# Three schedules of an attention stage rewritten as alternating even and odd steps, with the phase rounding done on VectorE

## The diff under test

ScalarE, VectorE and TensorE get two step programs each, `even` and `odd`, in place of one `step`. The order of functions on ScalarE is Sin, Sqrt, Exp in an even step and Exp, Ln, Sin in an odd one; before it was Exp, Sin, Sqrt in an even step and Ln, Exp, Sin in an odd one. The rounding of a phase to whole turns was an Identity with a large bias on ScalarE and one instruction on VectorE; now it is two instructions on VectorE. `onward` of a tile is done one step later, `factors` of two tiles stand together in the even step and go to the bank Y, the transposed rows are taken up one step later, and the logits of two tiles are made and copied out together, in the bank TK. The magnitude chain of a half is spread over four steps, and its seed is kept in `seed` instead of `turn`.

```diff
             def squares(h):
                 wait(act, a_in[h % 2], (h // 2 + 1) * 32)
-                wait(act, s["mag_ok"], h - 1)
+                wait(act, s["rden_ok"], h - 1)
...
             def absolute(h):
-                wait(act, s["phi_sum"], 2 * h - 2)
-                nc.scalar.activation(part(turn, h), part(are, h), ACT.Abs).then_inc(s["abs_re_ok"], 1)
+                wait(act, s["mag_ok"], h + 1)
+                nc.scalar.activation(part(seed, h), part(are, h), ACT.Abs).then_inc(s["abs_re_ok"], 1)
...
-            def rounded(n):
-                wait(act, s["phi_sum"], n + 1)
-                wait(act, s["phase_ok"], n)
-                phi = PH[:, 0:DM].rearrange("p (h d) -> p h d", d=D)
-                nc.scalar.activation(whole[:], phi, ACT.Identity, bias=big[:]).then_inc(s["whole_ok"], 1)
...
             def steps_out(n):
-                wait(act, s["f_ok"], n + 1)
+                wait(act, s["f_ok"], min(n + n % 2 + 1, NT))
                 wait(act, s["s_ok"], n - 3)
-                nc.scalar.activation(heads(fac, n % B), LX[0:C2, 0:H * FACTORS].rearrange("c (h r) -> c h r", r=FACTORS), ACT.Exp).then_inc(s["fac_ok"], 1)
+                nc.scalar.activation(heads(fac, n % B), Y[0:C2, (n + 1) % 2 * H * FACTORS:((n + 1) % 2 + 1) * H * FACTORS].rearrange("c (h r) -> c h r", r=FACTORS), ACT.Exp).then_inc(s["fac_ok"], 1)
...
             def logits_out(n):
-                wait(act, s["lg_ok"], n + 1)
-                nc.scalar.activation(lg[:, n, :], PH[:, 0:2 * E], ACT.Copy).then_inc(s["lg_out"], 1)
-            def step(n):
...
             def reduced(n):
-                wait(dve, s["whole_ok"], n + 1)
+                wait(dve, s["phi_sum"], n + 1)
+                wait(dve, s["phase_ok"], n)
                 wait(dve, s["trig_ok"], 2 * n - 6)
                 phi = PH[:, 0:DM].rearrange("p (h d) -> p h d", d=D)
-                nc.vector.scalar_tensor_tensor(out=heads(phase, n % B), in0=whole[:], scalar=ROUND, in1=phi,
-                                               op0=ALU.subtract, op1=ALU.subtract).then_inc(s["phase_ok"], 1)
+                nc.vector.tensor_scalar(whole[:], phi, ROUND, ROUND, ALU.add, ALU.subtract).then_inc(s["whole_ok"], 1)
+                wait(dve, s["whole_ok"], n + 1)
+                nc.vector.tensor_tensor(heads(phase, n % B), whole[:], phi, ALU.subtract).then_inc(s["phase_ok"], 1)
...
             def factors(n):
-                wait(pe, s["tail_ok"], n + 1)
+                wait(pe, s["lm_ok"], n // 2 + 1)
+                wait(pe, s["fac_ok"], n - (n + 1) % 2)
+                wait(pe, s["y_out"], n - 2 + n % 2)
                 for j in range(H):
                     x = lm[:, n % B * H + j].rearrange("p c d -> p (c d)")
-                    ins = nc.tensor.matmul(LX[0:C2, j * FACTORS:(j + 1) * FACTORS], x, cuts, start=True, stop=True)
+                    at = ((n + 1) % 2 * H + j) * FACTORS
+                    ins = nc.tensor.matmul(Y[0:C2, at:at + FACTORS], x, cuts, start=True, stop=True)
                 ins.then_inc(s["f_ok"], 1)
...
             def logits(n):
-                wait(pe, s["xt_out"], n + 1)
-                for c in range(KD):
-                    ins = nc.tensor.matmul(PH[:, 0:2 * E], xT[:, n % 2, c * P:(c + 1) * P], wg[:, c, :], start=(c == 0), stop=(c == KD - 1))
+                wait(pe, s["xt_out"], n + 2)
+                wait(pe, s["k_ev"], min(2 * n + 8, 2 * NT))
+                for i in range(2):
+                    for c in range(KD):
+                        ins = nc.tensor.matmul(TK[:, i * 2 * E:(i + 1) * 2 * E], xT[:, (n + i) % 2, c * P:(c + 1) * P], wg[:, c, :],
+                                               start=(c == 0), stop=(c == KD - 1))
                 ins.then_inc(s["lg_ok"], 1)
```

More of the change, by code:

```diff
@@ L141, in attention @@
         mark = sb("mark", [1, 1])
-        tiny, quarter, soft, big = (sb(n, [P, 1]) for n in ("tiny", "quarter", "soft", "big"))
+        tiny, quarter, soft = (sb(n, [P, 1]) for n in ("tiny", "quarter", "soft"))
         TQ, TK, SC, Y, PH, LX = (bank(n) for n in ("TQ", "TK", "SC", "Y", "PH", "LX"))
@@ L175, in part, with half @@
             return t[:, hf * BH // 2:(hf + 1) * BH // 2]
[L177 to L183, removed]
+        def half(h):
+            return h if h < HALVES else None
         def load_a(sp, h):
@@ L212, in _ @@
             load_qk(sp, 0)
-            sp.wait_ge(s["zeroed"], 8)
+            sp.wait_ge(s["zeroed"], 7)
             load_v(sp, 0)
@@ L238, in step @@
                     load_qk(sp, n + 1 + B)
[L239 to L243, removed]
+                h = half((n + 3) // 2 + 2)
+                if n % 2 == 1 and h is not None:
+                    sp.wait_ge(s["flip_ok"], h - 1)
+                    sp.wait_ge(s["ratio_ok"], h - 1)
+                    load_a(sp, h)
             sp.wait_ge(s["q_nat"], 1)
@@ L314, in seed_turn @@
                 wait(act, s["den_log"], h + 1)
-                nc.scalar.activation(part(turn, h), part(turn, h), ACT.Exp, scale=-1.0).then_inc(s["seed_ok"], 1)
+                nc.scalar.activation(part(seed, h), part(seed, h), ACT.Exp, scale=-1.0).then_inc(s["seed_ok"], 1)
             def angle(h):
@@ L375, in x_rows @@
                 wait(act, s["xt_ok"], n + 1)
-                wait(act, s["lg_ok"], n - 1)
+                wait(act, s["lg_ok"], n // 2)
                 nc.scalar.activation(xT[:, n % 2], PH[:, 0:DM], ACT.Copy).then_inc(s["xt_out"], 1)
             def logits_out(n):
-                wait(act, s["lg_ok"], n + 1)
-                nc.scalar.activation(lg[:, n, :], PH[:, 0:2 * E], ACT.Copy).then_inc(s["lg_out"], 1)
-            def step(n):
+                wait(act, s["lg_ok"], n // 2 + 1)
+                nc.scalar.activation(lg[:, n:n + 2, :], TK[:, 0:4 * E].rearrange("p (i e) -> p i e", e=2 * E), ACT.Copy).then_inc(s["lg_out"], 1)
+            def even(n):
                 m = n + 2 if n + 2 < NT else None
-                live, done = n < NT, n - 1 if 1 <= n <= NT else None
-                first, second = early(n), late(n)
-                if live:
+                e = n + 1 if n + 1 < NT else None
+                root, seeded = half(n // 2 + 3), half(n // 2 + 2)
+                if n < NT:
                     turned_q(n, 0)
                     turned_k(n, 0)
[L390 to L399, removed]
+                if 2 <= n <= NT + 1:
[3 more added lines that the diff above has]
+                if n < NT:
                     turned_q(n, 1)
@@ L402, in step @@
                 if m is not None:
-                    rounded(m)
-                if first is not None:
-                    squares(first)
+                    nc.scalar.preload_act_table(ACT.Sin)
+                    cos_sin(m)
+                if 1 <= n <= NT:
+                    y_rows(n - 1)
+                if n == 0:
+                    nc.scalar.preload_act_table(ACT.Sqrt)
+                    magnitude(2)
+                    absolute(2)
+                if root is not None:
+                    nc.scalar.preload_act_table(ACT.Sqrt)
+                    magnitude(root)
@@ L406, in step @@
+                if n == 0:
+                    nc.scalar.preload_act_table(ACT.Ln)
+                    logs(2)
+                if e is not None:
+                    nc.scalar.preload_act_table(ACT.Exp)
+                    onward_out(e)
+                if seeded is not None:
+                    seed_turn(seeded)
                 if m is not None:
-                    onward_out(m)
-                if first is not None:
-                    absolute(first)
+                    decays(m)
+                if e is not None:
+                    steps_out(e)
@@ new lines, in odd @@
+            def odd(n):
+                m = n + 2 if n + 2 < NT else None
+                e = n + 1 if n + 1 < NT else None
+                logged, angled = half((n + 5) // 2), half((n + 3) // 2)
+                if n < NT:
+                    turned_q(n, 0)
+                    turned_k(n, 0)
+                if e is not None:
+                    nc.scalar.preload_act_table(ACT.Exp)
+                    onward_out(e)
+                if 2 <= n <= NT + 1:
+                    x_rows(n - 2)
+                if m is not None:
+                    decays(m)
+                if n < NT:
+                    turned_q(n, 1)
+                    turned_k(n, 1)
+                if logged is not None:
+                    nc.scalar.preload_act_table(ACT.Ln)
+                    logs(logged)
+                if m is not None:
+                    nc.scalar.preload_act_table(ACT.Sin)
+                if 1 <= n <= NT:
+                    y_rows(n - 1)
+                if angled is not None:
+                    angle(angled)
+                if m is not None:
+                    cos_sin(m)
+                if 3 <= n:
+                    logits_out(n - 3)
@@ L424, in _ @@
             nc.scalar.preload_act_table(ACT.Sqrt)
-            act.wait_ge(s["zeroed"], 4)
```

(155 more changed lines are left out.)

39 lines of the change are left out of this document (6 added, 33 removed).

## The program it belongs to

```python
# attention, for each batch b (4), head h (8), channel (48), time t (768)
mag = np.sqrt(a_re * a_re + a_im * a_im)
scale = np.minimum(mag, 0.999) / (mag + 1e-06)
a_re_n, a_im_n = (a_re * scale, a_im * scale)
for t in range(S):
    new_re = ar * S_re - ai * S_im
    new_im = ar * S_im + ai * S_re
    S_re, S_im = (new_re + k[t] (x) v[t], new_im)
    y[:, :, t] = np.einsum('bhd,bhde->bhe', q[:, :, t], S_re)
# then: logits = x @ w_gate; the best expert e; gate * sigmoid(x @ w_output_gate) * relu(x @ w1[e]) @ w2[e]
# then: np.maximum(np.maximum(x @ w1, x @ w2), x @ w3) @ w_out
```

## Baseline

| | before |
|---|---|
| time, median of 3 (lowest to highest) | 1247.47 us (1246.11 to 1250.42) |
| the profiled execution: its time, its span | 1246.37 us, 1244.6 us |
| PE, PEld busy | 1082.9 us (87%), 930.1 us (75%) |
| DVE, ACT, POOL busy | 594.3 us (48%), 564.1 us (45%), 176.1 us (14%) |
| mean granted TensorE clock | 0.862 of full speed |
| `ysb`<-`Y`, the row of each step that closes a tile | 24 times, first at 82.1 us, last at 592.7 us |

### Profiler output for the unedited kernel

The page is one execution under the profiler, slowest core; times in us unless marked ns, Lnnn a source line. Parts: engine busy times, 40 slices in busy tenths (PEclk is TensorE's granted clock), DMA queues, the critical chain, the costliest instruction groups (busy, mean ns, idle before and its releaser), DMA issues. The chain is left out here.

```text
span 1244.6 us, 26148 instructions
## 1 busy us (share of the span) xinstructions
PE 1082.9 (87%) x10480; PEld 930.1 (75%) x10481; DVE 594.3 (48%) x965; ACT 564.1 (45%) x883; POOL 176.1 (14%) x145
## 2 busy tenths in 40 slices
PE   5767777677777868879899999999989999999997
PEld 3545555556556656657699999999988888888887
DVE  6566455555654654724555556565564121222220
ACT  6666566566466466441144455544453222222211
POOL 2210110101011010110230000000001222222222
PEclk9777767767767666865899999999999999999999
DMA  7421331332223322110643321321100000000000
GB/s 153 96 58 34 76 68 39 66 63 52 59 57 66 60 46 51 22 37 15 240 180 122 121 97 42 121 101 47 56 1 1 26 1 26 19 7 26 7 20 26
DMA packets 172043, 74.80 MB, mean 60 GB/s; under 512 B 152864, under 2 KB 165280, under 8 KB 171936
## 3 DMA queue, kind: packets, MB, share of 16 engines
q1 hardware_dynamic: 168864, 63.87, 20.2%
q0 software_dynamic: 3072, 9.44, 2.3%
HBM read 63.86 MB, written 9.44 MB: 59 GB/s over the span
## 5 line engine op out<-in xcount | busy, mean ns | idle before, releaser
L1104 PE MATMUL B<-xT,W 128*128 x1488 | 173.0, 277 | 2.5 <-issue 2.4
L1104 PEld LDWEIGHTS B<-xT,W 128*128 128x128 f32 x1488 | 170.7, 193 | 2.9 <-issue 2.9
L1026 DVE TENSOR_TENSOR W2l<-W,W2h 128x768 fp32r<-128x768 f32 x124 | 113.2, 955 | 37.4 <-ACT W2h L926 37.0
L1294 PE MATMUL L<-zT,high 128*128 128x512 f32 x324 | 126.8, 391 | 2.6 <-DVE low L1250 2.6
L1294 PE MATMUL L<-zT,low 128*128 128x512 f32 x324 | 126.7, 391 | 0.0
L1294 PE MATMUL L<-zT_low,high 128*128 128x512 f32 x324 | 126.6, 391 | 0.0
L926 ACT ACTIVATE W2h<-W 128x768 fp32r x124 | 104.6, 847 | 34.2 <-PE B L1122 31.8
L724 PEld LDWEIGHTS KV<-vblk,k3n 64*96 64x96 f32 x768 | 86.4, 196 | 37.5 <-issue 37.5
L724 PE MATMUL KV<-vblk,k3n 64*96 64x96 f32 x768 | 95.2, 286 | 1.2 <-DVE M L589 1.1
L750 PE MATMUL PH<-mats,ysb 128*128 128x128 f32 x72 | 21.3, 432 | 81.5 <-ACT ysb L372 81.5
L1202 POOL TENSOR_TENSOR h_low<-h_full,hz 128x512 fp32r<-128x512 f32 x36 | 46.4, 1289 | 314.0 <-ACT hz L1235 314.0
(11 more groups left out here) (182 smaller groups left out, 2124.0 us busy)
## 6 DMA issues: line engine op xcount, KB each, us to landing
W<-in_moe_w SPq DMA_DIRECT2D x16, 1536.0 KB
are<-in_a_re SPq DMA_DIRECT2D x12, 384.0 KB, 4.6
aim<-in_a_im SPq DMA_DIRECT2D x12, 384.0 KB, 5.2
qin<-in_q SPq DMA_DIRECT2D x24, 192.0 KB, 3.2
kin<-in_k SPq DMA_DIRECT2D x24, 192.0 KB, 3.5
vin<-in_v SPq DMA_DIRECT2D x24, 192.0 KB, 2.8
vblk<-in_v SPq DMA_DIRECT2D x96, 48.0 KB, 2.4
attention_rows<-ysb SPq DMA_DIRECT2D x24, 192.0 KB, 2.0
```

What stands on the lines that cost most here:

```text
L1026: nc.vector.tensor_tensor(W2l[:, g], w2raw[:, bass.ds(base + g * GC, GC)], W2h[:, g], ALU.subtract).then_inc(s["w2_low_ok"], 1)
L1104: ins = nc.tensor.matmul(banks[2 * p + half][:, j % 4 * P:(j % 4 + 1) * P], W1[:, w, c * FF + j * P:c * FF + (j + 1) * P], xf[:, bass.ds(x ...
L1294: ins = nc.tensor.matmul(out_, stationary(a_, c), moving(b_, c), start=(c == 0 and k == 0), stop=(c == count - 1 and k == 2))
```

## Timing with the edit

New time over old: 0.931, so faster.

The changed kernel takes 1166.91 us (median of 4, 1155.74 to 1179.44) beside 1248.95 us before (1246.11 to 1251.97). The ratio is 0.931, with a 95% interval of 0.924 to 0.939: faster by 6.9%, about 86 us (the medians differ by 82 us). The profiled execution is the slowest of the four, at 1179.44 us, and the ratio leaves it out.

A forecast was written before the change was run, and what follows sets the result against it. No engine was held saturated; ScalarE's busy time plus exposed waits, as hub of round trips to TensorE, set the attention step. 1247 - 45 (ScalarE work) - 17 (waits) = 1185 us, range 1140 to 1235 us.

The forecast's parts named there:

- work taken off ScalarE: ScalarE in the attention: fewer table loads and no rounding there save 1.9 us a step, 45 us in 24 steps.
- Four table loads instead of six: ScalarE, per two steps: saves 1.28 us a step if a load of the table already there is left out.
- The rounding, 0.58 us a step or 14 us: Phase rounding leaves ScalarE, saving 0.58 us a step; VectorE, not the hub, gets about 0.55 us a step more.
- ScalarE's busy time plus its waits as the length of a step: Attention step of 23.5 us: ScalarE, hub of round trips to TensorE, works 14.0 us and idles 9.5 us.
- The waits, "a tenth" or 17 us: ScalarE's waits for four TensorE results, 7.5 us a step: a tenth counted as net gain, 0.7 us a step.
- TensorE lay close behind: Attention: TensorE's 17.7 us of work a step at this clock limits what ScalarE's waits, up to 180 us, can give.
- The chain feared in the odd step: Scores, masks, rounding, sin, cos: 5 us or more in 12 odd steps costs 60 us, giving about 1262 us.

## Looking back

### Why the prediction was right, and where its sum was wrong

The direction and the range were right: 1185 us with 1140 to 1235 us was forecast, and 1166.91 us measured. The sum was made of the wrong parts, and it is luck that it came so close: 45 us were to come from work taken off ScalarE and 17 us from its waits. In the two traces ScalarE works 20 us less in the attention (337.97 to 318.13 us) and sits idle 46 us less (259.0 to 213.3 us).

**The main cause.** The transposed rows are now taken up one step later and the logits made in pairs, so that each step no longer ends with TensorE and ScalarE handing one tile back and forth. Put alone into the kernel before, this part brought 71 us by the ratio of the times (1173.56 us beside 1246.87 us); taken alone out of the changed kernel, it cost 48 us of the 86 us (1209.4 us beside 1166.91 us; 43 us between the medians). Before, a step's first transposes began 3.31 us after the copy of the output rows began, and with this part alone 1.21 us after it. TensorE's granted clock rose as well, from 0.72 to 0.79 between 60 and 460 us, and how much of the 71 us goes with that is open. The second part is the earlier `factors` in a bank of their own: alone 34 us (1210.79 us). 71 + 34 is more than 86, so the parts overlap or something else in the change costs time; no run has just the two together. With the late rows in, all the rest of the change brings only 7 us between the medians (1173.56 to 1166.91 us) or 15 us by the ratios.

**"Four table loads instead of six": wrong.** The prediction took 1.28 us a step, 31 us, from this, on the condition that a load of the table already there is left out. None was left out: the trace after shows six loads in two steps, the two repeated ones at 1283 ns each. The Trainium skill, page "ScalarE: Activation LUTs", section "What ACT_TABLE_LOAD costs", gives about 1283 ns for a load whatever the set, and the traces agree. The page adds about 1380 ns of drain to a switch, which the traces don't show: behind a load at such a switch (Sqrt after Sin) that starts at 262.40 us and lasts 1.28 us, the next instruction starts at 263.69 us. With the 22 repeated loads taken out as well, 28 us of work, the kernel took 1151.04 us, 8 us less by the ratios and 16 us by the medians. So the term would have been too large by about half or more even with its condition met.

**The rounding, 0.58 us a step or 14 us: wrong.** Alone in the kernel before it made the kernel 0.5% slower (1252.12 us beside 1246.87 us). ScalarE then waited 56.1 us for `onward` instead of 36.7 us. The prediction took ScalarE's busy time plus its waits as the length of a step and its work as time to be saved; here the work saved turned into waiting.

**The waits, "a tenth" or 17 us: the right mechanism, far too small.** ScalarE's waits for four results of TensorE (`factors`, `onward`, the logits, the transposed rows) were 7.5 us a step, 180 us in all. Three of the four are gone after the change and the fourth is down to 14.2 us. Taking away the last two alone brought 71 us, taking away that for `factors` alone 34 us. If the whole gain of 86 us is put down to these waits, it is about half of them instead of a tenth; that is an estimate, since the clock and, with the repeated loads out, ScalarE's work have a share too. The prediction feared that TensorE lay close behind, with 17.7 us of work a step, and so it cut this term. That is partly so: in the trace after, TensorE is busy 370.39 of 400 us, at a clock of 0.69. But the 17.7 us had been measured at a clock of 0.72 and were no floor: with the late rows alone, TensorE was busy 313.91 us for 5216 instructions in 60 to 460 us, at 0.79, where it had been busy 300.56 us for 4635.

**The chain feared in the odd step** (scores, masks, rounding, sin and cos) is there: ScalarE waited 23.7 us for the phase in 11 steps, 2.2 us each, where 5 us each were named as the way to a slower kernel. It cost something, not the gain. Other new waits, 40.4 us in 8 for the load of `a_im` and 37.9 us in 22 for `near`, weren't foreseen.

### What to carry to other kernels

In a loop of several engines with a fixed order each, look first at the end of the step: a round trip whose result nobody needs for long (here gate logits) but that stands before the next step's first work cost 2.1 us in each of 24 steps, and moving its take-up one step later was worth more here than trimming instructions. Work taken from an engine that afterwards waits for the same releaser gave nothing back. An order of functions that would allow fewer table loads saves none as long as the program still asks for each: count the loads in the program and in the trace.

### What the runs showed of the hardware that was not expected

TensorE can stand at its lower clock while its matmuls follow each other with hardly a gap. Its timeline in the changed kernel, in order:

```profile
238.95 1.57 PE L778 MATMUL KV<-vblk,k3n 64*96 64x96 f32 x16
...
247.86 0.52 PE L805 MATMUL PH<-mats,ysb 128*128 128x128 f32 x3 [1.60 <-DVE phase L540]
248.22 0.75 PE L753 MATMUL TQ<-mats,qn 128*96 128x128 f32 x4
249.42 1.06 PE L753 MATMUL TK<-mats,kn 128*96 128x128 f32 x4 [0.45 <-ACT lg L369]
250.41 2.87 PE L778 MATMUL KV<-vblk,k3n 64*96 64x96 f32 x16
...
261.43 2.87 PE L778 MATMUL KV<-vblk,k3n 64*96 64x96 f32 x16
...
277.52 2.87 PE L778 MATMUL KV<-vblk,k3n 64*96 64x96 f32 x16
...
283.18 1.60 PE L778 MATMUL KV<-vblk,k3n 64*96 64x96 f32 x16
```

Sixteen records of `KV` take 1.57 us at 2.4 GHz and 2.87 us at 1.2 GHz. The clock fell near 248.5 us, behind a wait of 1.60 us for the phase, and stayed low until about 282.5 us. In that stretch the matmuls have one idle time beside them, the 0.45 us at 249.42 us, and the weight loads show gaps of 1.08 us at most; from 251 to 282 us TensorE is busy all 31.00 us, at a granted clock of 0.50. With three cheap transposes a step done twice the clock over 60 to 460 us was 0.79 instead of 0.69, and over the whole run it was above that of every execution of the changed kernel. The Trainium skill, page "TensorE: Matmul & The Clock Gate", section "What's actually happening", says that "the default state is throttled, and activity releases the throttle"; the doubled transposes agree with that. The stretch of dense small matmuls at the lower clock doesn't, if activity is taken to be the busy time of the profile; these runs don't show what explains it.

The time of the changed kernel goes with this clock from one execution to the next: in the three that the ratio counts, spans of 1153.8, 1163.8 and 1166.1 us at 0.881, 0.869 and 0.868. The kernel before does so too: in the executions beside the experiments its spans ran from 1241.2 us at 0.865 to 1250.2 us at 0.855. In both that is about 0.9 us for each 0.001 of clock (an estimate from these spans), so the changed kernel isn't shown to be more sensitive to it, nor is it shown which of the two follows the other.
